# The opening of attention in a fused attention, routed MoE and PReLU FFN kernel: order of the first loads, constants and table loads, and products of ones

## The diff under test

The first k is loaded from ScalarE's queue, ahead of the small loads; the loads of batch 0 are taken out of the loop and need no waits at first; in all batches v of a pair is issued behind q and k of the next one. The ones are written first, and TensorE multiplies ones by ones 12 times before it waits for the identity, which is now built from the first pattern ahead of the other constants. ScalarE applies a sigmoid to a column of ones before it waits for `const_done`. The scores of pair 0, first step, are put ahead of the transposes of pair 1 on TensorE, and their sigmoids ahead of the rounding of pair 1 on ScalarE.

```diff
@@ -48,6 +48,7 @@
     LEAD = 6
     IDX_RING = 4
     RING = 3
+    FILLERS = 12
     V_RING = 6
     X_RING = 3
     SIDE = PAIRS // 2
@@ -231,6 +232,9 @@
         TX = RT[:, 512 - 2 * P:512]
 
 
+        ones_done = sem("ones_done")
+        diff_done = sem("diff_done")
+        ident_done = sem("ident_done")
         iota_done = sem("iota_done")
         const_step = sem("const_step")
         const_done = sem("const_done")
@@ -339,6 +343,11 @@
         def probs_of(n, step, h):
             return PROBS0 + 4 * n + 2 * step + h + 1
 
+        def pair_rows(src, b, hp):
+            return src[bass.ds(b, 1), 2 * hp:2 * hp + 2].rearrange("a h (p j) d -> p j (a h) d", p=P)
+
+        first_k = pair_rows(k, 0, 0)
+
 
 
 
@@ -421,18 +430,32 @@
 
         @block.sync
         def _(sp):
-            with sp.Fori(0, B) as b:
-                for hp in range(PAIRS):
-                    def rows(src):
-                        return src[bass.ds(b, 1), 2 * hp:2 * hp + 2].rearrange("a h (p j) d -> p j (a h) d", p=P)
-
-                    n = pair(b, hp)
+            def load_qk(b, hp, first):
+                n = pair(b, hp)
+                if not first or n >= RING:
                     sp.wait_ge(qk_turned, turned(n - RING, 1))
-                    sp.dma_start(q_in[hp % RING][:], rows(q)).then_inc(qk_loaded[hp % RING], 16)
-                    sp.dma_start(k_in[hp % RING][:], rows(k)).then_inc(qk_loaded[hp % RING], 16)
-                    sp.wait_ge(heads_done, heads(n - V_RING))
-                    sp.dma_start(v_in[hp % V_RING][:],
-                                 v[bass.ds(b, 1), 2 * hp:2 * hp + 2].rearrange("a h (p j) d -> p (a h) j d", p=P)).then_inc(v_loaded[hp % V_RING], 16)
+                sp.dma_start(q_in[hp % RING][:], pair_rows(q, b, hp)).then_inc(qk_loaded[hp % RING], 16)
+
+                if not first or n > 0:
+                    sp.dma_start(k_in[hp % RING][:], pair_rows(k, b, hp)).then_inc(qk_loaded[hp % RING], 16)
+
+            def load_v(b, hp, first):
+                if not first:
+                    sp.wait_ge(heads_done, heads(pair(b, hp) - V_RING))
+                sp.dma_start(v_in[hp % V_RING][:],
+                             v[bass.ds(b, 1), 2 * hp:2 * hp + 2].rearrange("a h (p j) d -> p (a h) j d", p=P)).then_inc(v_loaded[hp % V_RING], 16)
+
+            def load_batch(b, first):
+
+                for hp in range(PAIRS + 1):
+                    if hp < PAIRS:
+                        load_qk(b, hp, first)
+                    if hp > 0:
+                        load_v(b, hp - 1, first)
+
+            load_batch(0, True)
+            with sp.Fori(1, B) as b:
+                load_batch(b, False)
 
             for piece in range(PRE_ALL - PRE_RING, PRE_ALL):
                 sp.wait_ge(*stored(piece))
@@ -464,7 +487,7 @@
         def _(pool):
             for at, n, pattern, base, per_partition in IOTAS:
                 last = pool.iota(iota_i[:, at:at + n], pattern, base, per_partition)
-                last.then_inc(iota_done, 1)
+                last.then_inc(diff_done if at == I_DIFF else iota_done, 1)
 
             x_rows_p = x_rows.rearrange("(b p j) d -> b p j d", b=B, p=P)
             with pool.Fori(0, B) as b:
@@ -659,10 +682,14 @@
                 if not first:
                     turn_x(*at(i - 1))
 
-            pe.wait_ge(const_done, 1)
+
+            pe.wait_ge(ones_done, 1)
+            for i in range(FILLERS):
+                pe.matmul(psum[:, i % JT, 0:128], ones_f[:], ones_f[:], start=True, stop=True)
+            pe.wait_ge(ident_done, 2)
             turn_qk(0, 0)
+            score(0, 0, 0)
             turn_qk(0, 1, second=True)
-            score(0, 0, 0)
             score(0, 0, 1)
             pe.wait_ge(small_loaded, 32)
             work_on(0, 0, True, False)
@@ -890,8 +917,12 @@
 
         @block.scalar
         def _(act):
+            act.dma_start(k_in[0][:], first_k).then_inc(qk_loaded[0], 16)
             act.dma_start(w_gate_sb[:], w_gate.rearrange("(c p) e -> p c e", p=128)).then_inc(small_loaded, 16)
             act.dma_start(alpha_sb[:], alpha).then_inc(small_loaded, 16)
+
+            act.wait_ge(ones_done, 1)
+            act.activation(counts[:], ones_f[:, 0:1], ACT.Sigmoid)
             act.wait_ge(const_done, 1)
 
             def round_qk(b, hp, i, second=False):
@@ -936,7 +967,8 @@
             for hp in range(2):
                 for i in range(2):
                     round_qk(0, hp, i, second=(hp == 1))
-            sigmoids(0, 0, 0)
+                if hp == 0:
+                    sigmoids(0, 0, 0)
             for j in range(PRE_AHEAD):
                 load_pre(0, j)
             sigmoids(0, 0, 1)
@@ -1069,6 +1101,7 @@
 
         @block.vector
         def _(dve):
+            dve.memset(ones_f[:], 1.0).then_inc(ones_done, 1)
 
             dve.sem_inc(heads_done, HEADS0)
             dve.sem_inc(x_copied, X0)
@@ -1083,9 +1116,14 @@
             dve.sem_inc(x_turned, X_TURNED0)
             dve.sem_inc(pre_split, PRE0)
 
-            dve.wait_ge(iota_done, len(IOTAS))
+            dve.wait_ge(diff_done, 1)
+            dve.tensor_copy(iota_f[:, I_DIFF:I_DIFF + 128], iota_i[:, I_DIFF:I_DIFF + 128]).then_inc(ident_done, 1)
+            dve.wait_ge(ident_done, 1)
+            dve.tensor_scalar(ident[:], iota_f[:, I_DIFF:I_DIFF + 128], 0.0, None, ALU.is_equal).then_inc(ident_done, 1)
+            dve.wait_ge(iota_done, len(IOTAS) - 1)
             for at, n, _, _, _ in IOTAS:
-                last = dve.tensor_copy(iota_f[:, at:at + n], iota_i[:, at:at + n])
+                if at != I_DIFF:
+                    last = dve.tensor_copy(iota_f[:, at:at + n], iota_i[:, at:at + n])
             last.then_inc(const_step, 1)
             dve.tensor_scalar(expert_i[:], iota_i[:, I_COL:I_COL + 33], 4, 1, ALU.logical_shift_right,
                               ALU.bitwise_and).then_inc(const_step, 1)
@@ -1114,9 +1152,7 @@
             dve.tensor_scalar(bits[:], wrapped[:], float(1 << SHIFTS[0]), None, ALU.mult).then_inc(const_step, 1)
             dve.wait_ge(const_step, 10)
             dve.tensor_tensor(first_trial[:], bits[:], flip[:], ALU.bitwise_xor)
-            dve.tensor_scalar(ident[:], iota_f[:, I_DIFF:I_DIFF + 128], 0.0, None, ALU.is_equal)
             dve.tensor_scalar(upto[:], iota_f[0:P, I_DIFF:I_DIFF + P], 0.0, None, ALU.is_ge)
-            dve.memset(ones_f[:], 1.0)
             dve.memset(ones_b[:], 1.0)
             dve.memset(zeros[:], 0.0)
             dve.memset(gate_bias[:], -float(np.log(S)))
```

## The computation

```python
# q, k, v: (4, 12, 448, 64) float32
scores = (q @ k.transpose(0, 1, 3, 2)) / 8 - log(448)
x = (sigmoid(scores) @ v)             # laid out as 1792 tokens x 768
# routed MoE, 8 experts, capacity 224: greedy over all (token, expert) logits
logits = x @ w_gate
x[mask_e] = relu(x[mask_e] @ w1[e]) @ w2[e]      # for each expert e
# FFN on all tokens
h = x @ w_in                           # 768 -> 2048
out = (max(h, 0) + alpha * min(h, 0)) @ w_out
```

## Baseline

| | |
|---|---|
| time, three runs | 1077.91, 1081.5, 1083.42 us; median 1081.5 |
| profiled execution: time, span | 1083.01 us, 1081.3 us |
| TensorE matmul busy | 982.6 us (91%) |
| VectorE, ScalarE busy | 589.7 us (55%), 391.2 us (36%) |
| granted TensorE clock, mean | 0.965 |
| span 0 to 10 us: TensorE busy | 1.75 us |
| span 10 to 20 us: TensorE busy | 6.21 us |
| span 60 to 200 us: TensorE busy | 139.9 us |
| 224 KB load of q, k, v: median from issue to landing | 4.7, 5.7, 5.1 us |

### Its profile

One profiled execution on the slowest core, in us unless ns is written; L12 is line 12 of the kernel. 1 busy time (PEld: TensorE's weight loads), 2 busy tenths in 40 slices (PEclk: granted clock), 3 DMA queues, 4 the chain that ended last, 5 costly groups with the idle time before them and its releaser, 6 DMA issues.

```text
span 1081.3 us, 16533 instructions
## 1 busy us (share of the span) xinstructions
PE 982.6 (91%) x6336; PEld 861.2 (80%) x6336; DVE 589.7 (55%) x1452; ACT 391.2 (36%) x628; POOL 188.8 (17%) x202
## 2 busy tenths in 40 slices
PE   5999999814979799899999999999999999999994
PEld 3566666514969699789989999998899999989993
DVE  2344444487776646974965496497639637211110
ACT  4667676401042113345511223542122356122212
POOL 0000010003260010234401014350100335100001
PEclk9999999955989899999999999999999999999998
DMA  9689997314379576757796854769696446966501
GB/s 210 191 256 265 258 250 241 143 55 153 107 240 317 189 236 164 264 177 215 236 333 223 248 185 123 193 203 376 207 248 209 152 118 190 363 231 225 181 1 51
DMA packets 121476, 222.32 MB, mean 206 GB/s; under 512 B 51424, under 2 KB 69216, under 8 KB 121408
## 3 DMA queue, kind: packets, MB, share of 16 engines
q1 hardware_dynamic: 88064, 120.34, 35.6%
q0 software_dynamic: 21280, 91.59, 27.6%
q10 hardware_dynamic: 12064, 9.47, 3.1%
HBM read 184.84 MB, written 36.52 MB: 205 GB/s over the span
## 4 chain that ended last, share of the span: by engine, by line
PE 81%; DVE 11%; ACT 3%; DMA 3%; issue 2%; POOL 0%; SPq 0%; ACTq 0%; DVEq 0%; POOLq 0%
PE psum L865 19%; PE psum L853 19%; PE psum L800 10%; PE psum L830 9%; PE psum L624 7%; PE psum L609 7%; DVE hits L1320 5%; PE psum L795 2%; PE psum L593 2%; PE psum L825 1%; PE psum L641 1%; DMA raw<-in_moe_w_dram,w_idx 1%; PE psum L634 1%; DMA stage<-x_rows,tok_idx 1%; PE psum L747 1%
## 5 line engine op out<-in xcount | busy, mean ns | idle before, releaser
L853 PE MATMUL psum<-y_high,unit 128*128 128x448 f32 x768 | 232.5, 371 | 10.4 <-DVE y_low L1233 5.9
L865 PE MATMUL psum<-g_high,unit 128*128 128x448 f32 x768 | 231.4, 369 | 6.8 <-DVE g_low L1244 6.8
L853 PEld LDWEIGHTS psum<-y_high,unit 128*128 128x128 f32 x768 | 145.5, 189 | 24.3 <-issue 6.7
L865 PEld LDWEIGHTS psum<-g_high,unit 128*128 128x128 f32 x768 | 144.2, 188 | 21.5 <-DVE g_low L1244 10.1
L853 PE MATMUL psum<-y_low,unit 128*128 128x448 f32 x384 | 141.2, 368 | 0.0
L865 PE MATMUL psum<-g_low,unit 128*128 128x448 f32 x384 | 140.3, 365 | 0.0
L1216 DVE TENSOR_TENSOR unit<-raw,unit 128x768 fp32r<-128x768 f32 (+1 forms) x106 | 109.5, 1061 | 42.3 <-ACT unit L972 38.0
L998 ACT ACTIVATE above<-psum 128x448 f32<-128x448 f32 x64 | 35.0, 547 | 250.5 <-PE psum L853 250.5
L800 PE MATMUL psum<-x_high,unit 128*128 128x224 f32 x672 | 118.9, 278 | 3.0 <-DVE unit L1216 3.0
L1239 DVE SCALAR_TENSOR_TENSOR below<-below,neg_alpha,above 128x448 f32<-128x448 f32 x64 | 43.8, 684 | 142.5 <-ACT below L999 141.0
L830 PE MATMUL psum<-h_high,unit 128*128 128x224 f32 x672 | 115.4, 275 | 2.4 <-issue 2.4
(11 more groups left out here) (156 smaller groups left out, 1312.9 us busy)
## 6 DMA issues: line engine op xcount, KB each, us to landing
unit<-ffn_parts SPq DMA_DIRECT2D x120, 768.0 KB, 6.3
ffn_parts<-pre_parts POOLq DMA_DIRECT2D x24, 768.0 KB, 4.2
ffn_parts<-unit SPq DMA_DIRECT2D x8, 768.0 KB, 5.7
q_in<-in_q_dram SPq DMA_DIRECT2D x24, 224.0 KB, 4.7
k_in<-in_k_dram SPq DMA_DIRECT2D x24, 224.0 KB, 5.7
v_in<-in_v_dram SPq DMA_DIRECT2D x24, 224.0 KB, 5.1
x_rows<-x_tok POOLq DMA_DIRECT2D x8, 672.0 KB, 5.8
rank_in<-suit_flat POOLq DMA_DIRECT2D x6, 896.0 KB
```

Of the source, the lines that this page charges most:

```text
L853: last = pe.matmul(psum[:, IN_BANK, 0:PAIR], w, y[:, c, :], start=(c == 0 and i == 0), stop=(c == DC - 1 and i == 2))
L865: last = pe.matmul(psum[:, OUT_BANK + d, 0:PAIR], w, g[:, m % 2, :], start=(m == 0 and i == 0), stop=(m == FC - 1 and i == 2))
```

## Measured

Change in run time: -0.6%.

| | before | after |
|---|---|---|
| time, median | 1081.57 us (1077.91 to 1083.42) | 1074.66 us (1073.63 to 1075.68) |
| ratio, 95% interval | | 0.994 (0.9911 to 0.9969) |
| profiled execution: time, span | 1083.01, 1081.3 us | 1073.65, 1072.0 us |
| granted TensorE clock, mean | 0.965 | 0.961 |
| TensorE busy, 0 to 25 us | 12.55 us | 19.60 us, 5.1 of them products of ones |

The account below looks back on a forecast made before the run. The prediction took TensorE to set attention's pace, with slack in the opening. Second sigmoids 7.2 us earlier plus 1.1 and 0.7 us at the fast clock made 9.0, taken as 8.5: 1073 us, range 1068 to 1079.

Parts of the forecast that it names:

- the sum: Opening of attention: second sigmoids 7.2 us earlier, plus 1.1 and 0.7 us from fast-clock work; 9.0 us, taken as 8.5.
- Attention is paced by TensorE, so its start carries to the end: Attention, 28 to 208 us: TensorE waits only 1.2 us for sigmoids, so a gain at its start reaches the kernel's end.
- The steps of the opening: Opening of attention: transposes 6.2 to 7.4, scores until 10.2, second scores until 13.6, second sigmoids near 13.5 instead of 20.67.
- The waits of the old opening: Opening before: first transposes wait for the last constant until 6.91; ScalarE loads tables at 8.02 and 14.80, 1.28 us each.
- The clock is raised by the products of ones: Opening: 12 products of ones, from about 1 to 5 or 6 us, put later matmuls at 2.4 instead of 1.2 GHz.
- If the products of ones do not raise the clock, the same chain gives 4.3 us: Opening of attention: with the clock not raised, the gain is 4.3 us, inside half a per cent.
- Two table loads of 1.28 us each: Opening before, on ScalarE: tables loaded at 8.02 and 14.80 us, 1.28 us each, counted as slack.
- A lower granted clock in the expert stages as the way to slower: Expert stages: one hundredth less clock over 860 us takes 8.6 us back, more gives about 1084 us; slower, chance 0.05.

## Looking back

### Why the prediction was right, and where its split was not

The forecast was 1073 us (1068 to 1079) and faster; measured were 1074.66 us, 6.9 us less than before, where the sum had said 8.5 to 9.

**The main cause** is that the opening of attention lost 8.8 us of waits and slow matmuls, and that nothing behind it gave them back. In the traces the second `attend` (the products of pair 1's sigmoids with v) moved from 34.06 to 25.29 us, and the first gather of the experts from 259.99 to 251.40. By the times, most of it comes from two parts together, the sigmoid table loaded while data are on the way and the first scores and sigmoids put ahead of pair 1's transposes: added without the rest to the kernel before, these two gave a ratio of 0.9958 (0.9942 to 0.9973), 4.3 us between the medians of those runs; in their one trace they gave 3.5 of the 8.8 us. The table call alone gave nothing measurable (0.9999, 0.9976 to 1.0022). The products of ones brought the last 1.8 us in the trace; between medians (1076.05 without them, 1074.66 with them) it is 1.4 us, which the scatter of the times does not separate from nothing. The earlier first loads and the early identity were tried only together: with them the transposes began 0.8 us sooner (6.32 for 7.11 us), and the times show no difference (1076.05 and 1076.19 us).

**Attention is paced by TensorE, so its start carries to the end: right.** In the eight traces, whose second `attend` begins anywhere from 25.29 to 34.09 us, the span behind it is the same within 1.8 us (1045.9 to 1047.7; 1047.2 before and 1046.7 after). Each pair takes 8.0 us before and after, TensorE waits for sigmoids 1.6 us in all between 28 and 208 us (1.2 before), and the shift of 8.8 us at the second pair is still 8.6 us at the end of attention and at the first gather.

**The steps of the opening: right, each within 0.3 us.** Forecast and found: transposes from 6.2 and 6.23, scores until 10.2 and 10.2, second score step until 13.6 and 13.7, second sigmoids 13.5 and 13.72; the second `attend` 8.5 to 9.0 us earlier and 8.8. The terms of the sum fit as well: 7.2 us were forecast for the second sigmoids and 6.95 measured, 1.1 for the score step behind them and 1.1, 0.7 for the first `attend` and 0.7. The products of ones ended at 6.3, a little behind the forecast 5 or 6, and the first k was there by 6.3 too. The rates came from the kernel's own later rows at the fast clock, which is why they fitted.

**The waits of the old opening: named in part.** The prediction names the wait for the last constant (until 6.91 us) and the two table loads, and leaves out the load of pair 1's k. In the kernel before that load was issued at 4.81 and awaited until 10.46, with the chain that ended last running through it; the constants and the first table load lay beside that chain. With the early table call alone pair 1's transposes still waited for k until 10.92 us. That the forecast fits all the same is because its sum walks through the new order, where the first scores do not wait for pair 1.

**The clock is raised by the products of ones: right.** The same four transposes take 0.57 us behind them, 0.98 us without them. The Trainium skill, "TensorE: Matmul & The Clock Gate", Part 1, says that the default state is throttled and activity releases the throttle; these two numbers agree with it.

**"If the products of ones do not raise the clock, the same chain gives 4.3 us": wrong in the trace.** This put 4.7 us of the 9 on the ones. Without them the second `attend` was at 27.08, still 7.0 us earlier than before. The step took the clock to stay low until the first `attend`, as in the kernel before; but it rose by itself, by 12.7 us. Why it did is open. Short waits alone do not bring it: with the table call and the new order added to the kernel before, TensorE waited 1.34, 0.37 and 0.40 us, and the clock stayed low until the first `attend`. Nor do the longer waits of the old order (1.8 us for pair 1's k, 3.3 us for the sigmoids, in the kernel before) always keep it down: in that order it rose at 13.4 us with the ones added, after a wait of 2.7 us, and at 14.6 us with the table call added. Between medians the version without ones gained 4.6 us; that this is near the 4.3 is luck as far as the mechanism goes, and the whole change too gained less by medians (6.9) than in the traces.

**Two table loads of 1.28 us each: read rightly, worth more than their length.** The prediction names them and gives them no price apart. Taking the call out of the changed kernel cost 5.0 us in the trace, not 2.56: with a load on ScalarE TensorE waited 2.8 us instead of 1.5, and behind that wait both score steps ran at half pace, 2.5 us instead of 1.5. The other way round, the ones alone in the old order were worth 0.0 us: the clock had fallen again by the end of a wait of 2.7 us. The single worths of the parts cannot be added: taken out one by one they are 5.0 us for the table call, 1.8 for the ones and 1.7 for TensorE's new order, put in alone 1.8 us for the table call and 0.0 for the ones, each from one trace.

**A lower granted clock in the expert stages as the way to slower: did not come.** From 260 to 1070 us the granted clock is 0.98 in both traces, and the span after the first gather was 0.7 us shorter, not longer ((1081.3 - 259.99) - (1072.0 - 251.40)). The mean over the whole span went from 0.965 to 0.961.

**Traces and medians differ by 2.4 us.** The profiled execution of before took 1083.01 us, 1.4 above its median, that of after 1073.65, 1.0 below. The kernel before spread from 1077.2 to 1084.66 us over 19 executions. What varies in it was not shown; an early or late rise of the clock in its opening is one candidate. If so, the 8.8 us are the distance of two single executions, and the 6.9 us between medians are what the change is worth as a rule.

### What to carry to other kernels

Look in the first tens of microseconds for matmuls slower than the same ones later: there the order of work can cost twice, by its waits and by work at half pace behind them. Shorten TensorE's waits first (table loads called while data are on the way, independent work placed into each wait), and only then add products that raise the clock; alone, ahead of a wait of 2.7 us, they were worth nothing here. Follow the chain of the old kernel too: taking away a wait that lies beside it, as that for the constants did here, need not help by itself. Where TensorE paces the following stage without waits, price the whole opening by the start of the second round, and expect it at the end.

### What the runs showed of the hardware

The granted clock of these profiles reads 1.00 until its first recorded fall, whatever the pace of the matmuls. Granted clock of the first 25 us of the kernel before, and of the same kernel with the products of ones (stretch, its length, busy us of the engines with counts, then the granted clock, DMA share and GB/s):

```profile
0.00:25.00 25.00, 12.55 (x60) 9.33 (x60) 7.80 (x50) 9.27 (x12) 1.50 (x14) 1.00 1.04 210
```

```profile
0.00:25.00 25.00, 17.29 (x86) 14.01 (x88) 7.81 (x50) 9.37 (x13) 1.49 (x14) 0.77 1.05 210
```

The first kernel shows 1.00 and yet runs its score steps in 2.6 us, which are later 1.4 to 1.5; the second shows 0.77 because the clock was up for a while and its fall is recorded. At the start of a launch the pace of equal matmuls tells the level, 1.2 or 2.4 GHz, and the column doesn't.

After waits of 1.14, 1.16 and 1.51 us the clock was still up; where TensorE had waited 2.05, 2.06, 2.7 and 2.8 us it fell. Behind the two shortest of these it fell only after work had begun again (at about 13.4 where the wait ended at 13.05, at 18.2 where it ended at 17.11); in the two longer ones it fell during the wait (granted clock 0.50 from 10.2 us on, work again from 10.44; 0.50 from 9.5 us on, work again from 10.15).

The rise is not fixed by TensorE's pace alone. In the kernel before, the transposes of pair 1 and the first score step began at 10.46 and 12.14 us and ran at half pace to the end; with the ones added they began at 10.44 and 12.12, and the clock rose at 13.4, though it had fallen at 10.2.

Without the ones, the same sequence of matmuls at the same spacing found the clock up by 12.68 us when it began at 6.32, and still low at 21 us when it began at 7.11. The Trainium skill, "TensorE: Matmul & The Clock Gate", Part 1, says that activity is watched in a window that runs freely and does not reset when a kernel starts, so that the moment of the rise depends on where in it the first matmul falls. A dependence on the moment of the start would fit these two traces, but they differ in their loads and constants too, and no run here varied the start alone.

A table load of ScalarE took 1.28 us in all these traces, and the first rounding began 0.01 us behind its end (8.02 and 9.31 us in the kernel before). Called first, the sigmoid's table served the rounding as well: one load in the opening instead of two.
